# Second router's logits as row products on VectorE, and h transposed ahead of the next block's first layer

## The edit

The second router's weights are copied once to all partitions (`wg_all`, 128 x 512 x 8). VectorE makes the logits of a block from the scaled rows y: for each of 8 experts it multiplies y with `wg_all[:, :, e]`, whose elements lie 8 floats apart, and sums over the 512 columns; a drain follows each product. `turn_y`, `keep_y`, `logits2` and `keep_log` are gone. The scaling of y goes from VectorE to ScalarE and waits for the logits of the block before. TensorE does `turn_h(b)` and `turn_x(b + 2)` ahead of `up(b + 1)`, and `up` waits for the low part of x only ahead of the passes that read it. VectorE does both weight splits behind the low part of x, at the end of a block's turn. A skipped block's turn holds the logits of the block before too.

```diff
-        ROWS_SIZE = 8 * (DC + FH) * CAP + 4 * CB * DM
+        ROWS_SIZE = max(8 * (DC + FH) * CAP + 4 * CB * DM, 8 * (DM + F) + 4 * F + 4 * BLK1 * E + 4 * DM * E)
...
+        wg_all = at("wg_all", ROWS + 8 * (DM + F) + 4 * F + 4 * BLK1 * E, [P, DM, E])
...
-        wgb = sb("wgb", [P, DC, E])
-        xg, y_sb, yT = sb("xg", [P, DM]), sb("y_sb", [P, DM]), sb("yT", [P, DC, P])
+        xg, y_sb = sb("xg", [P, DM]), sb("y_sb", [P, DM])
+        product, log_now = sb("product", [P, DM]), sb("log_now", [P, E])
...
             def up(b):
                 par = buffer_of(b, 0)
-                pe.wait_ge(x_kept, b + 1)
+                pe.wait_ge(x_high, b + 1)
 
                 pe.wait_ge(relu_half, b * 2)
                 for f in range(2):
                     passes = [(a, w, c) for a, w in TERMS for c in range(DC)]
                     for n, (a, w, c) in enumerate(passes):
+                        if f == 0 and a == 1 and c == 0:
+                            pe.wait_ge(x_kept, b + 1)
                         cols = slice(c * F + f * HALF, c * F + (f + 1) * HALF)
                         last = nc.tensor.matmul(ps_s[:, f, :], xs[:, a, c * P:(c + 1) * P], weights(par, w, cols),
                                                 start=(n == 0), stop=(n == len(passes) - 1))
...
-            def turn_y(b):
-                pe.wait_ge(scaled, b + 1)
-                pe.wait_ge(y_kept, b + Y0)
-                for c in range(DC):
-                    last = nc.tensor.transpose(ps_o[:, 1, c * P:(c + 1) * P], y_sb[:, c * P:(c + 1) * P], ident[:])
-                last.then_inc(y_turned, 1)
-
-            def logits2(b):
-                pe.wait_ge(y_kept, b + 1 + Y0)
-
-                pe.wait_ge(log_kept, b + Y0)
-                for c in range(DC):
-                    last = nc.tensor.matmul(ps_s[:, 2, 0:E], yT[:, c, :], wgb[:, c, :], start=(c == 0), stop=(c == DC - 1))
-                last.then_inc(logged, 1)
-
-            def all_steps(b, first, more):
-
-                if more >= 1:
-                    up(b + 1)
+            def all_steps(b, more):
+
                 turn_h(b)
                 if more >= 2:
                     turn_x(b + 2)
-                if not first:
-                    turn_y(b - 1)
+                if more >= 1:
+                    up(b + 1)
                 down_(b)
...
-            def keep_y(b):
-                act.wait_ge(y_turned, b + 1)
-
-                act.wait_ge(logged, b + Y0)
-                nc.scalar.activation(yT[:].rearrange("p c r -> p (c r)"), ps_o[:, 1, :], ACT.Copy).then_inc(y_kept, 1)
-
-            def steps(b, first, more, e=None, par=None):
+            def scale_y(b):
+                act.wait_ge(down, b + 1)
+
+                act.wait_ge(y_put, b * 16)
+                act.wait_ge(logged, b)
+                nc.scalar.activation(y_sb[:], ps_o[:, 0, :], ACT.Copy, scale=table[:, 1, bass.ds(b, 1)]).then_inc(scaled, 1)
+
+            def steps(b, more, e=None, par=None):
 
                 def split(kind, chunks):
                     if e is not None:
                         high_w(b, e, par, kind, chunks)
 
+                high_h(b)
                 split(0, range(DC))
-                high_h(b)
                 if more >= 1:
                     relu(b + 1)
                 if more >= 2:
                     high_x(b + 2)
-                if not first:
-                    keep_y(b - 1)
                 split(1, range(DC))
-
-            def all_steps(b, first, more):
-                if first:
-                    steps(b, first, more, 0, 1)
+                scale_y(b)
...
             def no_steps(b, more):
 
-                keep_y(b - 1)
+                act.wait_ge(down, b + 1)
+                act.wait_ge(y_put, b * 16)
+                act.wait_ge(logged, b)
                 count_next(more)
                 act.sem_inc(h_high, 2)
+                act.sem_inc(scaled, 1)
...
-            def scale_y(b):
-                dve.wait_ge(down, b + 1)
-
-                dve.wait_ge(y_put, b * 16)
-                dve.wait_ge(y_turned, b)
-                nc.vector.tensor_scalar(y_sb[:], ps_o[:, 0, :], table[:, 1, bass.ds(b, 1)], None, ALU.mult).then_inc(scaled, 1)
-
-            def keep_log(b):
-                dve.wait_ge(logged, b + 1 + Y0)
-                nc.vector.tensor_copy(logits_2[:, bass.ds(b, 1), :].rearrange("p a e -> p (a e)"), ps_s[:, 2, 0:E]).then_inc(log_kept, 1)
-
-            def steps(b, first, more, e=None, par=None):
+            def log_y(b):
+                dve.wait_ge(scaled, b + 1)
+                for e in range(E):
+                    nc.vector.scalar_tensor_tensor(product[:], y_sb[:], 1.0, wg_all[:, :, e], ALU.mult, ALU.mult,
+                                                   accum_out=log_now[:, e:e + 1])
+                    dve.drain()
+                nc.vector.tensor_copy(logits_2[:, bass.ds(b, 1), :].rearrange("p a e -> p (a e)"), log_now[:]).then_inc(logged, 1)
+
+            def steps(b, more, e=None, par=None):
 
                 def split(kind, chunks):
                     if e is not None:
                         low_w(e, par, kind, chunks)
 
-                split(0, range(DC))
                 low_h(b)
+                if not (isinstance(b, int) and b == 0):
+                    log_y(b - 1)
                 if more >= 2:
                     low_x(b + 2)
-                split(1, range(DC // 2))
-                scale_y(b)
-                if not first:
-                    keep_log(b - 1)
-                split(1, range(DC // 2, DC))
-
-            def all_steps(b, first, more):
-                if first:
-                    steps(b, first, more, 0, 1)
+                split(0, range(DC))
+                split(1, range(DC))
...
             def no_steps(b, more):
 
-                keep_log(b - 1)
+                log_y(b - 1)
                 count_next(more)
                 dve.sem_inc(h_kept, 2)
-                dve.sem_inc(scaled, 1)
...
+            dve.wait_ge(wg_all_in, 16)
             low_x(0)
...
-            for t, w, dst in ((0, wg1, wg[:, :, 0:E]), (1, wog, wg[:, :, E:2 * E]), (2, wg2, wgb[:])):
+            for w, dst in ((wg1, wg[:, :, 0:E]), (wog, wg[:, :, E:2 * E])):
                 sp.dma_start(dst, w.rearrange("(c p) e -> p c e", p=P)).then_inc(gates_in, 16)
+            every = wg2.rearrange("(o d) e -> o (d e)", o=1).to_broadcast([P, DM * E])
+            sp.dma_start(wg_all[:].rearrange("p d e -> p (d e)"), every).then_inc(wg_all_in, 16)
```

More of the change, by code:

```diff
@@ L49 @@
 NORM0 = 4
-Y0 = 1
 INIT = 4
@@ L157, in program @@
         free = ROWS + 8 * (DC + FH) * CAP
-        assert 8 * (DM + F) + 4 * F + 4 * BLK1 * E <= ROWS_SIZE
         wg = sb("wg", [P, DC, 2 * E])
@@ L221, in program @@
         gates_in = sem("gates_in")
+        wg_all_in = sem("wg_all_in")
         slope_got = sem("slope_got")
@@ L277, in program @@
         y_put = sem("y_put")
-        y_turned = sem("y_turned")
-        y_kept = sem("y_kept")
         rows2_in = [sem(f"rows2_in{j}") for j in range(CB)]
@@ L292, in program @@
         logged = sem("logged")
-        log_kept = sem("log_kept")
         block = ctx.enter_context(nc.Block())
@@ L648, in act_logits @@
         def act_logits(act):
-            act.wait_ge(gates_in, 48)
+            act.wait_ge(gates_in, 32)
             nc.scalar.activation(wgs[:, :, 0:2 * E], wg[:], ACT.Copy).then_inc(gates_high, 1)
@@ L939, in all_steps @@
                     turn_x(b + 2)
-                if not first:
-                    turn_y(b - 1)
+                if more >= 1:
+                    up(b + 1)
                 down_(b)
-                if not first:
-                    logits2(b - 1)
             def count_next(more):
@@ L953, in no_steps @@
             def no_steps(b, more):
-                turn_y(b - 1)
-                logits2(b - 1)
+                pe.wait_ge(scaled, b)
                 count_next(more)
@@ L959, in no_steps, with block_step @@
                 pe.sem_inc(down, 1)
[L961 to L964, removed]
+            def block_step(b, more=2):
                 if more == 0:
                     with is_used(pe, b):
-                        all_steps(b, first, 0)
+                        all_steps(b, 0)
                     with pe.Else():
@@ L971, in block_step @@
                 with is_used(pe, b + 1):
-                    all_steps(b, first, more)
+                    all_steps(b, more)
                 with pe.Else():
                     with is_used(pe, b):
-                        all_steps(b, first, 0)
+                        all_steps(b, 0)
                         count_next(more)
@@ L982, in pe_experts @@
             turn_x(1)
-            block_step(0, first=True, sure=True)
+            all_steps(0, 2)
             with pe.Fori(1, BLK2 - 1) as b:
-                block_step(b, sure=True)
+                all_steps(b, 2)
             with pe.Fori(BLK2 - 1, BLK1 - 2) as b:
@@ L989, in pe_experts @@
             block_step(BLK1 - 1, more=0)
```

(22 more changed lines are left out.)

## The computation

```python
x = attention(q, k, v)                      # 3072 x 512, float32
e_idx = argmax(x @ w_gate, axis=1)          # first mixture, 8 experts, F = 1024
h = maximum(x[mask] @ w1[e], 0.0)
ye = h @ w2[e]
out[mask] = gate_w[mask, None] * eom[mask, e, None] * ye      # y
...
logits = y @ moe2_w_gate                    # second router, 512 x 8
# each token goes to an expert in the order of all logits, at most 384 to one
h = maximum(y[mask] @ w1[e], 0.0)           # second mixture
out[mask] = h @ w2[e]
```

## Baseline

| what | value |
|---|---|
| time, median of 3 runs | 1293.66 us (1272.77 to 1361.39) |
| the profiled execution | 1253.07 us, span 1251.4 us |
| TensorE (PE) matmuls busy over the span | 1061.2 us (85%) |
| VectorE (DVE) busy over the span | 608.5 us (49%) |
| ScalarE (ACT) busy over the span | 412.6 us (33%) |
| stretch 500 to 600 us, in the blocks: PE / DVE / ACT busy | 100.00 / 42.41 / 38.56 us |
| first-layer matmuls (line 891) / second-layer matmuls (line 914) | x696 each, so 29 blocks of 24 |
| chain of waits that ended last | PE 82%, DVE 10% |

### Its profile

One profiled execution on the slowest core, in us unless ns is written; L12 is line 12 of the kernel. 1 busy time (PEld: TensorE's weight loads), 2 busy tenths in 40 slices (PEclk: granted clock), 3 DMA queues, 4 the chain that ended last, 5 costly groups with the idle time before them and its releaser, 6 DMA issues.

```text
span 1251.4 us, 22824 instructions
## 1 busy us (share of the span) xinstructions
PE 1061.2 (85%) x6424; PEld 872.4 (70%) x6425; DVE 608.5 (49%) x1575; ACT 412.6 (33%) x886; POOL 190.4 (15%) x242
## 2 busy tenths in 40 slices
PE   6999999998738999999999999322327999999995
PEld 4667666666626888888888887221216889998884
DVE  4555555555775242452452434456564445544441
ACT  3445444443413243343353333000001334433320
POOL 1221122120001111111111111100002022233210
PEclk9999999998868999999999999555556999999998
DMA  7444534441404241441441404000001444455300
GB/s 124 103 101 101 122 94 98 112 97 56 175 1 173 100 170 40 168 168 36 173 164 39 170 26 160 18 1 0 0 0 51 151 163 147 162 184 184 117 26 25
DMA packets 146399, 125.16 MB, mean 100 GB/s; under 512 B 102893, under 2 KB 115181, under 8 KB 146352
## 3 DMA queue, kind: packets, MB, share of 16 engines
q1 hardware_dynamic: 137552, 97.59, 26.2%
q0 software_dynamic: 8800, 27.01, 6.1%
HBM read 105.70 MB, written 20.71 MB: 101 GB/s over the span
## 4 chain that ended last, share of the span: by engine, by line
PE 82%; DVE 10%; issue 4%; DVEq 2%; ACT 1%; DMA 1%; POOL 0%; SPq 0%; POOLq 0%; ACTq 0%
PE ps_s L891 13%; PE ps_o L914 13%; PE ps_s L343 9%; PE ps_o L1306 7%; PE ps_o L374 6%; PE ps_s L1290 6%; PE ps_pT L1290 5%; PE ps_pT L357 5%; PE ps_s L1306 4%; PE ps_t L1464 2%; PE ps_s L930 2%; PE ps_pT L902 2%; PE ps_t L327 2%; PE ps_o L922 1%; PE ps_t L728 1%
## 5 line engine op out<-in xcount | busy, mean ns | idle before, releaser
L891 PE MATMUL ps_s<-w_split_parts,xs 128*128 x696 | 167.4, 397 | 4.2 <-DVE xs L1112 3.2
L914 PE MATMUL ps_o<-w_split_parts,hs 128*128 x696 | 165.3, 393 | 0.9 <-ACT hs L1015 0.8
L891 PEld LDWEIGHTS ps_s<-w_split_parts,xs 128*128 128x128 f32 x696 | 130.1, 190 | 31.0 <-issue 5.2
L914 PEld LDWEIGHTS ps_o<-w_split_parts,hs 128*128 128x128 f32 x696 | 128.5, 188 | 26.6 <-issue 1.4
L466 DVE CUSTOM_DVE_ANT_0 arena_p<-ps_s,arena_b 128x256 f32<-128x256 f32 (+1 forms) x192 | 76.9, 401 | 112.6 <-PE ps_s L343 103.1
L343 PE MATMUL ps_s<-kT,qT 64*128 64x256 f32 (+1 forms) x384 | 128.6, 416 | 0.7 <-ACT qT L522 0.7
L535 ACT ACTIVATE arena_p<-arena_p,min_s 128x256 f32<-128x256 f32 (+1 forms) x192 | 94.0, 490 | 85.9 <-DVE min_s L466 81.5
L1015 ACT ACTIVATE hs<-ps_pT 128x512 fp32r<-128x512 f32 x58 | 31.5, 595 | 229.6 <-PE ps_pT L902 229.6
L1306 PE MATMUL ps_o<-w_split_parts,hs 128*128 128x512 f32 x384 | 94.2, 397 | 0.0
L1128 DVE TENSOR_TENSOR w_split_parts<-raw,w_split_parts 128x1024 f32 (+1 forms) x68 | 79.5, 1220 | 26.9 <-issue 24.0
L1118 DVE TENSOR_TENSOR hs<-ps_pT,hs 128x512 fp32r<-128x512 f32 x58 | 37.3, 684 | 112.5 <-ACT hs L1015 109.2
(11 more groups left out here) (259 smaller groups left out, 1684.0 us busy)
## 6 DMA issues: line engine op xcount, KB each, us to landing
raw<-in_moe_w SPq DMA_DIRECT2D x32, 2048.0 KB, 9.2
y_rows<-y_sb POOLq DMA_DIRECT2D x31, 256.0 KB, 2.3
kn<-in_k SPq DMA_DIRECT2D x32, 192.0 KB, 3.4
qn<-in_q SPq DMA_DIRECT2D x32, 192.0 KB, 3.5
vn<-in_v SPq DMA_DIRECT2D x32, 192.0 KB, 2.9
x_rows<-arena_x SPq DMA_DIRECT2D x96, 64.0 KB, 1.6
va<-in_v SPq DMA_DIRECT2D x32, 120.0 KB, 2.6
va<-in_v SPq DMA_DIRECT2D x32, 40.0 KB, 2.5
```

What stands on the lines that cost most here:

```text
L891: last = nc.tensor.matmul(ps_s[:, f, :], xs[:, a, c * P:(c + 1) * P], weights(par, w, cols), start=(n == 0), stop=(n == len(passes) - 1))
L914: last = nc.tensor.matmul(ps_o[:, 0, :], hs[:, a, c * P:(c + 1) * P], weights(par, 2 + w, slice(c * DM, (c + 1) * DM)), start=(n == 0), st ...
```

## Timing with the edit

Slower: a run takes 8.6% more time than it did.

The changed kernel is slower: the ratio to the kernel before is 1.086, 95% interval 1.075 to 1.097. Its median of 10 is 1423.82 us (1362.39 to 5531.89) against 1274.33 us (1254.81 to 1361.39). The ratios here count only executions near each kernel's fastest, since others ran longer by some per cent or more, among them the profiled executions of two experiments (the order alone, and the splits left out with strided weights). The profiled execution took 1381.55 us, its span 1379.9 us, against 1253.07 and 1251.4 us before.

A forecast was written before the change was run, and what follows sets the result against it. TensorE bounded the blocks before, with VectorE busy 42%; VectorE's added work would lengthen them. Blocks +22 and +65, near +87, and the end +23 made +110 us on the profiled execution; forecast 1385 us, range 1280 to 1435.

The forecast's parts named there:

- sum of 110 us: Whole kernel: near +87 us over the blocks, +23 at the end, little for the larger weight load, on the profiled execution.
- strongest case against it: VectorE's products: stride costs nothing, 0.85 us each, 9 us hide under TensorE; about 1275 us (within 2%: 0.16).
- TensorE saves 1.15 us a block.: TensorE's blocks: transpose of y (0.36 us) and 8 small matmuls (0.79 us) go, about 33 us over 29 blocks.
- A strided product takes 1.3 to 1.5 us with its accumulator and drain, the logits 11.5 us.: VectorE's eight products a block: weights read 32 bytes apart at 2.1 to 2.4 ns an element.
- A block without a split takes 14.3 us: VectorE's turn: logits 11.5 us, low parts of h and x 2, exposed waits 0.8; TensorE needs 12.4, before 13.5.
- The splits are no longer hidden, 65 us.: VectorE's weight splits, 8 x 1.22 us in each of 7 further experts, no longer hidden: some 65 us.
- where the prediction had 22: The blocks apart from the weight splits: +22 us over 28 blocks.
- the predicted +87 us for the blocks: All blocks: +22 us over 28 blocks plus 65 us for the weight splits.
- The end grows by 23 us.: Last scaling to routing: from 11.5 us to 35 us, three rounds of logits one after another.
- The larger load of weights at the start: Loading the second router's weights to all partitions: little time added, no size given.

## Afterwards

### Why the prediction was right, and where its sizes were off

The prediction said slower by some 110 us, 1385 us in all with a range of 1280 to 1435, at 0.76 for slower by over 2%. The kernel became slower by 8.6% (7.5 to 9.7%), and its median of 1423.82 us lies in the range, near its upper end. The mechanism was right: the logits take VectorE longer than its turn has room for, the stride makes them longer still, and the weight splits are no longer fully hidden. That the sum of 110 us met the measured 110.5 us of the stretches from the first block to the second routing is in part luck: its terms were wrong by up to 27 us, with opposite signs. The profiled execution grew by 128.5 us, and the 19.1 us of it that lie ahead of the first block were in no term.

**The main cause of the outcome.** VectorE works through its program in order, and the change puts eight products of 512 columns a block into it, which read weights 32 bytes apart and take 1.13 us each. In a block with a weight split (9.2 us) VectorE's turn then is some 21 us, where TensorE needs 12.25; in a block without one its work is about 11.9 us, just under TensorE's, and waits between the engines bring it to 14.3. The stride is the larger part of the loss. With the weights laid out contiguously and nothing else changed in the blocks, a product took 0.69 us, and the stretches from the first block to the second routing fell from 520.5 to 446.9 us: 73.6 of the 110.5 us. With VectorE's part of seven of the eight splits left out as well they fell to 404.5 us, below the 410.0 us of the kernel before.

**The rivals.** The new order of TensorE, ScalarE and VectorE, with the logits left on TensorE, ran at 1.001 of the kernel before (0.995 to 1.007). Making the high part of h ahead of the scaling of y, which takes the wait for the logits out of its way, brought 11 us in the stretches (520.5 to 509.5). The prediction's own strongest case against it, a stride that costs nothing and about 1275 us, fails twice: the stride costs 0.44 us a product, and even with contiguous products the kernel took 1.027 of the time before (1.001 to 1.053), because a block behind a split took up to 20.4 us. Not tested is the place of the logits in VectorE's program: they stand ahead of the low part of x, for which TensorE waited 51.8 us.

**"TensorE saves 1.15 us a block."** Right, at 1.29 us: where VectorE keeps up, the blocks take 12.25 us, where they took 13.54. With VectorE's load cut to fit, the stretch from the first to the last second layer was 357.3 us against 380.7. The larger work of VectorE ate this gain.

**"A strided product takes 1.3 to 1.5 us with its accumulator and drain, the logits 11.5 us."** The mechanism was right and the size too high. One took 1.13 us and mostly started 1.15 to 1.29 us after the one before it, and the logits of a block took 9.5 to 10.3 us, 9.7 of it busy. By 0.15 us fixed (the prediction's estimate, from contiguous operations of 248 and 1024 elements), that is 1.9 ns an element, where the contiguous one at 0.69 us has 1.06. The estimate had taken 2.1 to 2.4 from a single small reduction with another stride (96 bytes, 192 elements). The Trainium skill, page SBUF — State Buffer, section Door 1: The DMA port swizzle, says that SBUF has 16-byte lines and that an access which crosses to a new line pays a penalty; the trace agrees, 1128 ns at a stride of 32 bytes, where every element lies in a new line, against 691 ns contiguous. The page VectorE: DVE Perf Modes of the Trainium skill, section Mode 1× (REGULAR) — the baseline, counts odd strides among what the plain mode takes at one result a cycle; here the measurement decides against that.

**"A block without a split takes 14.3 us": logits 11.5, low parts 2, exposed waits 0.8.** The sum came out for such blocks, the terms did not. Here is one in the timeline of the changed kernel, from its first product to the first of the next block:

```profile
528.25 1.12 DVE L1110 SCALAR_TENSOR_TENSOR product<-y_sb,wg_all 128x512 f32<-128x512 f32 x1
...
538.17 0.17 DVE L1113 COPY logits<-log_now 128x8 f32 x1 [0.18 <-issue]
538.28 0.69 DVE L1086 TENSOR_TENSOR xs<-ps_t,xs 128x512 fp32r<-128x512 f32 x1
...
541.38 1.29 DVE L1092 TENSOR_TENSOR hs<-ps_pT,hs 128x512 fp32r<-128x512 f32 x2 [2.41 <-ACT hs L990]
...
542.59 1.17 DVE L1110 SCALAR_TENSOR_TENSOR product<-y_sb,wg_all 128x512 f32<-128x512 f32 x1
```

It is 14.3 us: 10.1 of logits, 1.8 of low parts, and a wait of 2.4 us for the high part of h, which stands on ScalarE behind the scaling (ScalarE in turn waited 1.5 us ahead of it for nothing that the profile shows). So the exposed wait was three times the 0.8 us put down, and the logits were smaller by 1.4. Over all blocks VectorE waited 57.9 us for the high part of h.

With seven of the eight splits left out and the stride kept, the blocks took 14.8 us on average (415.2 us over 28), so here the sum was too low. What the prediction missed is that a wait of TensorE can cost twice. In the changed kernel TensorE stood idle for most of 504.0 to 510.0 us, and in the 9.6 us after that its granted clock was 0.68 on average, between the level of 1.2 GHz (0.5) and that of 2.4 GHz (1.0); the first layer took 7.63 us there, against 5.7 us in a block without the wait. Over all blocks the first layer's matmuls summed to 192.8 us against 167.4. How much of these 25.4 us the total pays was not tested. Neither engine is busy all the time: in 412 to 870 us of the changed kernel TensorE was busy 380.5 and VectorE 371.1 of 458 us.

The busy times by stretch of the changed kernel show it (length, busy us of PE, PEld, DVE, ACT and POOL, then granted clock, DMA share, GB/s):

```profile
504.00:510.00 6.00, 1.01 (x9) 0.80 (x8) 5.38 (x12) 0.57 (x1) 0.00 (x0) 0.94 0.57 217
510.00:519.60 9.60, 8.72 (x29) 6.86 (x30) 8.00 (x14) 1.80 (x4) 2.71 (x3) 0.68 0.17 55
519.60:525.00 5.40, 5.40 (x26) 4.42 (x26) 3.15 (x6) 1.09 (x2) 0.00 (x0) 1.00 0.00 0
```

**"The splits are no longer hidden, 65 us."** Too high. Cutting VectorE's part of these seven splits to almost nothing shortened the blocks by 38 us with strided products and by 42 us with contiguous ones (399.4 to 357.3). A split takes the time in which VectorE would have waited for the high part of h: behind the split at 489.15 us it went straight on to the low part of h, while in the blocks without one it stood idle 2.4 and 4.0 us. And the block after the long one took 12.24 us (519.4 to 531.7 us), where the two after it took 14.95 and 14.6. Without these splits the blocks still were 42.3 us longer than before, where the prediction had 22; so one term was 20 us too low and the other 27 us too high, and the predicted +87 us for the blocks met a measured +80.0.

**"The end grows by 23 us."** Near: from the last scaling to the routing it went from 11.5 to 32.1 us, 20.6 more. The three rounds of logits took 9.5 to 9.8 us each, not 11.5, two of them for skipped blocks. Counted from the last matmul of the last block it is 12.4 to 35.5 us, 23.1 more, because the last scaling itself now waits for the logits of the block before. With products of 0.69 us the end was 23.2 us.

**Not foreseen.** The first block's way from its first to its second layer grew by 7.4 us (16.9 to 24.3). It grew as much in the new order alone, with the logits left on TensorE (24.4): in both TensorE transposes x of block 2 ahead of the first layer of block 1, and waits for the gather of it, 5.62 us in the changed kernel. The larger load of weights at the start, taken as little, was little: a run that has it started its last score matmuls at 302.2 us, the kernel before at 299.3. The changed kernel, with the same load, started them at 320.6 us; why attention ended later there is open.

### What to carry to other kernels

Before work is moved to an engine that is half idle, add up that engine's whole turn in the worst block, with what other work was hiding in its idle time, and compare it with the turn of the engine that bounds. VectorE's share of 42% looked like room, but 9.7 us of products and 9.2 us of splits in one in-order turn do not fit under 12.25. Where the work alone does fit, as 11.9 us under 12.25, look for what the engine waits for within its turn: 2.4 us were enough to make it the longer one. Lay out an operand that is read hundreds of times so that its inner stride is one element: eight copies on an idle engine, 248 reads, gave back 73.6 us. And count a wait of TensorE at more than its length where the granted clock is lower behind it.

### What the runs showed of the hardware

- A multiply with a sum over 512 float32 columns on VectorE took 691 ns with contiguous operands and 1128 ns with one operand 32 bytes apart, and it is followed by an accumulator read of 0.07 to 0.13 us. With TensorE idle, as in the end of the changed kernel and from 504.3 to 508.9 us, the strided one took 1.08 us; beside TensorE's matmuls mostly 1.12 to 1.21. The contiguous one took 0.68 to 0.70 us in either case. Why only the strided one gets longer was not tested.
- The attention stage, the same code in all runs, started its last score matmuls at 299.3 us in the kernel before, and at 302.2 to 340.5 us in the others, with no order by what was changed. In the changed kernel pairs of score matmuls of 64x256 still took 1.22 us at 54.1 us, where in the kernel before they took 0.70 us from 22.2 us on, with a granted clock that reads 1.00 in both. What ends the slow part earlier or later was not tested. Stages are better compared by their own start and end than by totals.
- A DMA of 4096 elements of 4 bytes held attention up: in 20 to 40 us the DMA engines were 98% busy and moved 2 GB/s, and from 40 to 80 us TensorE was busy 19.5 of 40 us and waited 19.9 us for a load of q.
